# A fused causal conv and rational feed-forward kernel: x and w_in loaded by one DMA each, low parts of w_in made on TensorE

**Trace summary.** How to read it: one execution, slowest core, us unless ns; L and a number is a source line. 1 busy time by engine, 2 the same in 40 slices (tenths; PEclk the granted TensorE clock), 3 DMA queues, 4 the chain that set the end, 5 groups by cost and what they waited for, 6 DMA issues and landing times.

```text
span 1385.2 us, 19121 instructions
## 1 busy us (share of the span) xinstructions
PE 1308.2 (94%) x6912; PEld 1176.5 (85%) x6912; DVE 1201.6 (87%) x841; ACT 1256.8 (91%) x1030; POOL 1035.9 (75%) x672
## 2 busy tenths in 40 slices
PE   0279999999999999999999999999999999999997
PEld 0268989989998988999888899999889899988987
DVE  2979898899899889989898998988999898898875
ACT  0379999999999999999999999999999999999995
POOL 0969887788788778878887888877788887787210
PEclk9989999999999999999999999999999999999998
DMA  2435455544544554554454455545445455533432
GB/s 90 126 92 135 97 120 125 125 91 111 127 103 114 131 120 89 120 119 111 111 134 111 92 125 111 120 111 134 99 95 134 105 119 118 130 80 80 102 73 65
DMA packets 35486, 152.21 MB, mean 110 GB/s; under 512 B 3992, under 2 KB 10260, under 8 KB 35472
## 3 DMA queue, kind: packets, MB, share of 16 engines
q0 software_dynamic: 18432, 100.67, 36.9%
q1 hardware_dynamic: 16752, 51.36, 11.1%
q10 hardware_dynamic: 288, 0.00, 0.0%
HBM read 38.78 MB, written 12.58 MB: 37 GB/s over the span
## 4 chain that ended last, share of the span: by engine, by line
PE 90%; DVE 3%; SPq 3%; ACT 2%; DMA 1%; issue 1%; DVEq 0%; ACTq 0%
PE ops L690 47%; PE hps L680 41%; SPq L245 1%; PE hps L658 1%; PE hps L665 1%; DMA num<-in_moe_w_in 1%; SPq L254 1%; DVE gate L607 1%; ACT den L474 1%; ACT num L482 1%; ACT beta L477 1%; DVE gate L545 0%; DVE num L623 0%; SPq L257 0%; ACT den L455 0%
## 5 line engine op out<-in xcount | busy, mean ns | idle before, releaser
L690 PE MATMUL ops<-wo,gate 128*128 128x192 f32 x4096 | 701.7, 327 | 4.4 <-DVE gate L607 3.5
L690 PEld LDWEIGHTS ops<-wo,gate 128*128 128x128 f32 x4096 | 675.6, 190 | 31.1 <-issue 12.5
L623 DVE TENSOR_TENSOR num<-num,hps 128x1536 f32<-128x1536 f32 (+1 forms) x192 | 301.5, 1570 | 129.1 <-ACT num L482 129.0
L331 POOL TENSOR_TENSOR conv<-conv,prod 128x768 f32<-128x768 f32 (+2 forms) x192 | 396.2, 2064 | 15.0
L607 DVE SCALAR_TENSOR_TENSOR gate<-num,coef,den 128x1536 f32<-128x1536 f32 (+1 forms) x192 | 402.4, 2096 | 2.3 <-issue 1.4
L327 POOL TENSOR_TENSOR prod<-xwin,taps 128x768 f32<-128x768 f32 (+2 forms) x192 | 334.2, 1740 | 3.4
L626 DVE SCALAR_TENSOR_TENSOR num<-num,coef,hps 128x1536 f32<-128x1536 f32 (+1 forms) x192 | 314.2, 1636 | 6.8
L482 ACT ACTIVATE num<-hps,coef 128x1536 f32<-128x1536 f32 (+1 forms) x192 | 287.0, 1495 | 0.0
L350 POOL DMA_DIRECT2D den<-beta x128 | 112.7, 881 | 228.2 <-ACT beta L477 220.2
L458 ACT ACTIVATE den<-den 128x1536 f32<-128x1536 f32 (+1 forms) x192 | 258.6, 1347 | 5.2
L455 ACT ACTIVATE den<-den 128x1536 f32<-128x1536 f32 (+1 forms) x192 | 259.6, 1352 | 0.0
(11 more groups left out here) (50 smaller groups left out, 725.9 us busy)
## 6 DMA issues: line engine op xcount, KB each, us to landing
den<-beta POOLq DMA_DIRECT2D x128, 768.0 KB, 5.8
xwin<-in_x SPq DMA_DIRECT2D x30, 960.0 KB
out<-out_sb SPq DMA_DIRECT2D x32, 384.0 KB, 5.2
taps_raw<-in_weight_gen SPq DMA_DIRECT2D x32, 112.0 KB, 4.8
wo<-in_moe_w_out SPq DMA_DIRECT2D x1, 1536.0 KB, 15.1
num<-in_moe_w_in SPq DMA_DIRECT2D x2, 512.0 KB, 6.5
num<-in_moe_w_in SPq DMA_DIRECT2D x4, 256.0 KB, 9.0
xwin<-in_x SPq DMA_DIRECT2D x1, 768.0 KB
```

The lines of the kernel that those rows point to most:

```text
L331: pool.tensor_tensor(conv[parity][:, cols], conv[parity][:, cols], prod[k % 2][:, cols], ALU.add).then_inc(conv_steps, 1)
L623: dve.tensor_tensor(slot(num, g), slot(num, g), h_of(q), ALU.mult).then_inc(num2_ready, 1)
L690: last = pe.matmul(ops[:, j // 2, (j % 2) * D:(j % 2 + 1) * D], gate[:, g % GATE_RING, n * COLS + j * P:n * COLS + (j + 1) * P], wo[:, c, ...
```

**Timings so far.**

| | before |
|---|---|
| median of 3 runs | 1386.74 us |
| the profiled execution | 1387.04 us |
| its span in the trace | 1385.2 us |
| TensorE busy | 1308.2 us (94%) |
| ScalarE busy | 1256.8 us (91%) |
| VectorE busy | 1201.6 us (87%) |
| GpSimd busy | 1035.9 us (75%) |
| chain that ended last, share on TensorE | 90% |

**Task.**

```python
# x (4, 4096, 192), weight_gen (4, 4096, 8, 7), w_in (192, 2048), w_out (2048, 192), a (4,), b (2,), float32
w = np.exp(weight_gen - np.max(weight_gen, axis=-1, keepdims=True))
w = w / (np.sum(w, axis=-1, keepdims=True) + 1e-09)
x_pad = np.concatenate([np.zeros((B, K - 1, D)), x], axis=1)
x_unf = x_pad[:, idx, :].reshape(B, S, K, H, D // H)      # idx = arange(S)[:, None] + arange(K)
y = np.einsum('bshk,bskhg->bshg', w, x_unf).reshape(B * S, D)
h = y @ w_in
P = a[0] + a[1] * h + a[2] * h**2 + a[3] * h**3
Q = 1.0 + abs(b[0]) * abs(h) + abs(b[1]) * h**2
out = (P / (Q + 1e-6)) @ w_out
```

**Modification.** On the host, x is laid out as one row per partition with the 6 tokens before it in front (zeros at the start of a sequence), and w_in is stacked to 128 x 2 x 2048 with its last 64 rows twice. Every load of x, the first ones too, is then one DMA over all partitions, and w_in comes in four pieces of one DMA each. The first loads are queued in a new order. The low part of w_in is no longer subtracted on VectorE: for each piece TensorE adds w_in times the identity and the high part times minus the identity in PSUM, and ScalarE copies the sum out. The second tile's conv is computed by GpSimd alone, and its first transposes move from group 2 to group 4 of tile 0.

```diff
-FIRST_XT1 = 2
+FIRST_XT1 = 4
...
+    PIECES = 4
+    PIECE = FF // PIECES
...
+        WI_LO_BANKS = ((BANK0, BANK1), (0, 1), (3, 4))
+
+        def wi_lo_bank(piece, n):
+            if piece < len(WI_LO_BANKS):
+                return hps[:, WI_LO_BANKS[piece][n], :]
+            return ops[:, n, :]
...
-        DVE_HEADS = (22 * NH // 32, 12 * NH // 32)
-        SEQS = P // SEQ_PARTS
-        HALO_DMAS = SEQS
-
+        DVE_HEADS = 22 * NH // 32
...
-            def load_halo(n, tokens):
-
-                sp.wait_ge(halo_zero, n + 1)
-                for q in range(SEQS):
-                    rows = slice(q * SEQ_PARTS + 1, (q + 1) * SEQ_PARTS)
-                    sp.dma_start(xwin[n][rows, 0:tokens * D],
-                                 before(tokens)[rows.start - 1:rows.stop - 1, :]).then_inc(x_loaded[n], 16)
-
-            def load_wi(half):
-
-                units = slice(half * FF // 2, (half + 1) * FF // 2)
-                for to, frm in ((wi_stage[:, 0, units], w_in[0:P, units]),
-                                (wi_stage[0:D1, 1, units], w_in[P:D, units]),
-                                (wi_stage[D1:P, 1, units], w_in[P:D, units])):
-                    sp.dma_start(to, frm).then_inc(wi_loaded[half], 16)
+            def load_wi(piece):
+
+                units = slice(piece * PIECE, (piece + 1) * PIECE)
+                sp.dma_start(wi_stage[:, :, units], w_in[:, :, units]).then_inc(wi_loaded[piece], 16)
+
+            def load_x(s, parity):
+                sp.dma_start(xwin[parity][:, :],
+                             x_windows[:, bass.ds(s * ROW, (TOK + HALO) * D)]).then_inc(x_loaded[parity], 16)
 
             def load_taps(s, parity):
                 sp.dma_start(taps_raw[parity][:, :], taps_part[:, bass.ds(s * TAPW, TAPW)]).then_inc(taps_loaded[parity], 16)
 
-            ahead = HALO - TOK
-            sp.dma_start(taps_raw[0][:, :], taps_part[:, 0:TAPW]).then_inc(taps_loaded[0], 16)
-            sp.dma_start(taps_raw[1][:, :], taps_part[:, TAPW:2 * TAPW]).then_inc(taps_loaded[1], 16)
-            sp.dma_start(xwin[0][:, HALO * D:], x_part[:, 0:ROW]).then_inc(x_loaded[0], 16)
-            load_halo(0, HALO)
+            load_taps(0, 0)
+            load_taps(1, 1)
+            load_x(0, 0)
+            load_wi(0)
+            load_wi(1)
+            load_x(1, 1)
+            load_wi(2)
+            load_wi(3)
             sp.wait_ge(pre_sub, 1)
             load_taps(2, 0)
-            load_wi(0)
-            sp.dma_start(xwin[1][:, ahead * D:], x_part[:, 0:2 * ROW]).then_inc(x_loaded[1], 16)
-            load_halo(1, ahead)
-            load_wi(1)
-            sp.dma_start(wo[:, :, :], w_out.rearrange("(c p) d -> p c d", p=P)).then_inc(wo_loaded, 16)
-
-            def load_x(s, parity):
-                sp.dma_start(xwin[parity][:, :],
-                             x_part[:, bass.ds(s * ROW - HALO * D, (TOK + HALO) * D)]).then_inc(x_loaded[parity], 16)
-
             sp.wait_ge(pre_sub, 2)
             load_taps(3, 1)
+            sp.dma_start(wo[:, :, :], w_out.rearrange("(c p) d -> p c d", p=P)).then_inc(wo_loaded, 16)
             sp.wait_ge(conv_steps, CONV_STEPS)
             sp.wait_ge(conv_by_dve, CONV_STEPS)
             load_x(2, 0)
@@ -292,8 +281,6 @@
                     load_taps(t + 4, odd)
                 if more_x:
                     sp.wait_ge(conv_steps, CONV_STEPS * (t + 2))
-                    if first:
-                        sp.wait_ge(conv_by_dve, 2 * CONV_STEPS)
...
-            pool.memset(ident[:, :], 0.0).then_inc(ident_ready, 1)
-            pool.wait_ge(ident_ready, 1)
-            pool.affine_select(out=ident[:, :], in_=ident[:, :], compare_op=ALU.not_equal, fill=1.0, base=0,
-                               pattern=[[-1, P]], channel_multiplier=1).then_inc(ident_ready, 1)
+            for n, (matrix, value) in enumerate(((ident, 1.0), (minus_ident, -1.0))):
+                pool.memset(matrix[:, :], 0.0).then_inc(ident_ready, 1)
+                pool.wait_ge(ident_ready, 2 * n + 1)
+                pool.affine_select(out=matrix[:, :], in_=matrix[:, :], compare_op=ALU.not_equal, fill=value, base=0,
+                                   pattern=[[-1, P]], channel_multiplier=1).then_inc(ident_ready, 1)
...
                 pool.wait_ge(pre_taps, s + 1)
-                pool.wait_ge(halo_zero, 2)
-                pool.wait_ge(x_loaded[s], after_dmas(s, s, HALO_DMAS))
+                pool.wait_ge(x_loaded[s], after_dmas(s, s))
                 for n in range(CONV_STEPS):
-                    conv_step(s, n, s, s * CONV_STEPS, DVE_HEADS[s])
+                    conv_step(s, n, s, s * CONV_STEPS, DVE_HEADS if s == 0 else 0)
...
@@ -432,14 +419,31 @@
             act.activation(root[:, 0:1], absb[:, 1:2], ACT.Ln, bias=1e-30).then_inc(root_log, 1)
             act.wait_ge(root_log, 1)
             act.activation(root[:, 0:1], root[:, 0:1], ACT.Exp, scale=0.5).then_inc(root_guess, 1)
-            for half in range(2):
-                units = slice(half * FF // 2, (half + 1) * FF // 2)
-                act.wait_ge(wi_loaded[half], 3 * 16)
+            def wi_hi_piece(piece):
+
+                units = slice(piece * PIECE, (piece + 1) * PIECE)
+                act.wait_ge(wi_loaded[piece], 16)
                 act.activation(wi_hi[:, :, units], wi_stage[:, :, units], ACT.Copy).then_inc(wi_hi_ready, 1)
+
+            def wi_lo_piece(piece):
+
+                units = slice(piece * PIECE, (piece + 1) * PIECE)
+                for n in range(2):
+                    act.wait_ge(wi_lo_in_psum, 2 * piece + n + 1)
+                    act.activation(wi_lo[:, n, units], wi_lo_bank(piece, n), ACT.Copy).then_inc(wi_lo_ready, 1)
+
+            wi_hi_piece(0)
+            wi_hi_piece(1)
+            wi_lo_piece(0)
+            wi_hi_piece(2)
+            wi_lo_piece(1)
+            wi_hi_piece(3)
+            wi_lo_piece(2)
             hi_part1(0, 0, hps[:, BANK1, :])
             hi_part0(0, 0)
             act.wait_ge(pre_sub, 3)
             tap_exp(taps[0], pre_exp)
+            wi_lo_piece(3)
...
                     if first and q == 0:
-                        act.wait_ge(wi_lo_ready, 2)
+                        act.wait_ge(wi_lo_ready, 2 * PIECES)
...
-            dve.memset(xwin[0][:, 0:HALO * D], 0.0).then_inc(halo_zero, 1)
-            dve.memset(xwin[1][:, 0:(HALO - TOK) * D], 0.0).then_inc(halo_zero, 1)
...
-            def pre_conv(s):
-
-                count = DVE_HEADS[s]
-                cols = slice(0, count * HEAD_DIM)
-                done = s * CONV_STEPS
+            def pre_conv():
+
+                cols = slice(0, DVE_HEADS * HEAD_DIM)
 
                 def product(k):
-                    to = heads(dprod[k % 3]) if k else heads(conv[s])
-                    dve.tensor_tensor(to[:, 0:count, :], shifted(xwin[s], k)[:, 0:count, :],
-                                      tap(taps[s], k)[:, 0:count, :], ALU.mult).then_inc(conv_by_dve, 1)
-
-                dve.wait_ge(pre_taps, s + 1)
-                dve.wait_ge(x_loaded[s], after_dmas(s, s, HALO_DMAS))
+                    to = heads(dprod[k % 3]) if k else heads(conv[0])
+                    dve.tensor_tensor(to[:, 0:DVE_HEADS, :], shifted(xwin[0], k)[:, 0:DVE_HEADS, :],
+                                      tap(taps[0], k)[:, 0:DVE_HEADS, :], ALU.mult).then_inc(conv_by_dve, 1)
+
+                dve.wait_ge(pre_taps, 1)
+                dve.wait_ge(x_loaded[0], after_dmas(0, 0))
                 product(0)
                 product(1)
                 for k in range(1, TAPS):
                     if k + 1 < TAPS:
                         product(k + 1)
-                    dve.wait_ge(conv_by_dve, done + 2 * k)
-                    dve.tensor_tensor(conv[s][:, cols], conv[s][:, cols], dprod[k % 3][:, cols],
+                    dve.wait_ge(conv_by_dve, 2 * k)
+                    dve.tensor_tensor(conv[0][:, cols], conv[0][:, cols], dprod[k % 3][:, cols],
                                       ALU.add).then_inc(conv_by_dve, 1)
-
-            def wi_lo_half(half):
-
-                units = slice(half * FF // 2, (half + 1) * FF // 2)
-                dve.wait_ge(wi_hi_ready, half + 1)
-                dve.tensor_tensor(wi_lo[:, :, units], wi_stage[:, :, units], wi_hi[:, :, units].bitcast(F32),
-                                  ALU.subtract).then_inc(wi_lo_ready, 1)
...
-            dve.wait_ge(halo_zero, 2)
             pre_softmax_end(0, 0)
             pre_softmax_end(1, 1)
-            pre_conv(0)
+            pre_conv()
...
             dve.tensor_scalar(root[:, 2:3], root[:, 2:3], 0.5, None, ALU.mult).then_inc(root_ready, 1)
-            wi_lo_half(0)
             dve.wait_ge(conv_steps, CONV_STEPS)
             pre_softmax_start(2, 0)
             lo_part1(0, 0, hps[:, BANK1, :])
             lo_part0(0, 0)
-            wi_lo_half(1)
             pre_softmax_end(2, 0)
-            pre_conv(1)
...
@@ -611,10 +600,10 @@
                 for q in range(GROUPS):
                     i = GROUPS * t + q
```

(95 more changed lines are left out.)

**Forecast.** TensorE was taken to bound the running kernel, so the gain is idle time removed before its steady stretch: 22 + 7 - 2 = 27 us, giving 1359.5 us, with a range of 1352 to 1369 us.

**After the run.** New time over old: 0.9852, so faster.

The changed kernel takes 1365.51 us (median of 4 runs, 1364.39 to 1366.95), against 1386.59 us before: a ratio of 0.9852 with a 95% interval of 0.984 to 0.9864. That is 21.1 us less, where 27 us were forecast. Its profiled execution took 1365.68 us with a span of 1363.9 us.

The account below looks back on a forecast made before the run.

Parts of the forecast that it names:

- First product near 30 us, 22 us earlier: Start of tile 0 on TensorE: full-width loads let the first product start at 30 us, 22 us earlier.
- The DMA rate was estimated at 190 GB/s: First loads: 4.3 MB full-width from 2.5 us at about 190 GB/s, x there near 9 us.
- Another 7 us from VectorE free of the second conv: Tile 0's first group: VectorE finishes it 15 us after the first product instead of 21 us, another 7 us.
- Nothing for the transposes moved to group 4: Tile 1's first transposes, moved from group 2 to group 4 of tile 0: the forecast sum has no term.
- 2 us off for GpSimd: Second conv on GpSimd alone ends near 46 us, only 20 us ahead; waits to give up, so 2 us off.
- The identity matmuls: Sixteen on TensorE before the first product, mostly in idle time; the last four add about 3.5 us.
- The slower outcome: GpSimd hands TensorE the third conv late, costing a fraction of a microsecond per tile: 1392 us; chance of slower 0.02.

**Why the prediction was right on the side and the range, and short by a step it left out.**

**The main cause.** The kernel became 21.1 us faster (1386.59 to 1365.51 us) because its first loads no longer hold up the start. The halo rows of the first tile had been read by four DMAs of 31 rows each, and for 12 us one of the 16 DMA engines moved them at 26 GB/s; with one DMA over 128 partitions per load the rate is 371 GB/s. The first conv starts at 9.31 us instead of 31.99 us and the first product at 29.11 us instead of 52.19 us, and as TensorE is busy for 40 of 40 us in the steady part, the head start is kept to the end. With the loads alone changed, and the low parts of w_in and the share of the second conv left on VectorE, the kernel took 1365.38 us: the whole measured gain. How that gain splits between the layout of x, that of w_in and the new order of the loads is not shown, as no run changes one of them alone.

**First product near 30 us, 22 us earlier: right.** It came at 29.11 us, 23.1 us earlier. The DMA rate was estimated at 190 GB/s, from slices that shared the time with the narrow transfers, and measured nearly twice that from 6 us on. That x was there near 9 us all the same, as forecast, is luck: up to 6 us the rate was only 52 to 133 GB/s. The first conv, from 9.31 to 23.4 us, sets the point of the first product, and its end was placed at 22.5 us.

**Another 7 us from VectorE free of the second conv: right up to the third group, and more than forecast.** The forecast put the third group 15 us behind the first product in place of 21 us, which makes 6 us and not 7. It came 12.4 us behind it, at 41.48 us, 32.1 us ahead of before. But by tile 1 the lead was 20.1 us.

**Nothing for the transposes moved to group 4: the step that failed.** The change moves the first transposes of tile 1 from group 2 to group 4 of tile 0, and the sum of the prediction has no term for it. With them at group 3, and all else as changed, the kernel took 1359.23 us: the forecast of 1359.5 us. At group 4 they cost 6.3 us by this chain:
- GpSimd ends the second conv at 46.06 us and issues the accumulating DMA of group 0. The fourth load of x, which waits for the same conv, was issued 0.09 us after it. The DMA took 9.9 us; its median from 100 us on is 5.8 us.
- ScalarE waits for that DMA until 55.98 us, and only behind it works on group 3. The low part of tile 1's transposes is made behind group 3 on ScalarE and VectorE, at 67.17 us.
- TensorE stands 7.70 us in front of its first second product until then, as both use the same PSUM bank. The 24 matmuls behind that wait took 6.42 us, where another 24 of the same kind took 4.06 us at 83.76 us; the mean granted clock from 68 to 90 us was 0.90, and 1.00 from 160 to 200 us.

The chain can be shortened at other links too. With the fourth load of x held until the DMA had landed, ScalarE used the result at 51.79 us and the kernel took 1360.70 us. Both edits together gave 1359.40 us, no more than the earlier transposes alone, and TensorE then waited 4.2 us for the third conv.

**2 us off for GpSimd: not what failed.** The prediction saw that GpSimd, alone with the second conv, would end it near 46 us and be only 20 us ahead (46.06 us, against 66.48 us before), and took only 2 us off because it had waits to give up. In the changed kernel it could not: it waited 6.20 us for ScalarE until 81.84 us, which had waited for TensorE, and the lead at tile 1 stayed at 20.1 us. With the transposes at group 3 GpSimd ended the second conv no earlier (46.17 us), but tile 1 was 26.9 us ahead, so it did give up its waits.

With VectorE's share of the second conv put back and tile 1's transposes at group 2, and all else as changed, the kernel took 1359.92 us. So GpSimd alone (1359.23 us) and with VectorE's help (1359.92 us) are alike as long as the transposes come early; no run gives the share back and leaves the transposes at group 4.

**The identity matmuls** were priced at 3.5 us ahead of the first product, with no gain of their own beyond VectorE's time. The last four took the 3.0 us from 26.07 to 29.11 us, but the earlier ones also kept TensorE from the first transposes until 25.20 us, 1.8 us after the first conv. In all the product came 0.4 us later with them (29.11 us) than with the subtractions on VectorE (28.76 us). They paid elsewhere: with the low parts back on VectorE and the rest as changed the kernel took 1368.46 us, 3 us more, as the subtractions slowed GpSimd's conv steps to 2.40 and 2.68 us. With the second conv shared they gave 5.5 us (1365.38 to 1359.92 us).

**The slower outcome did not arise.** GpSimd late with the third conv cost TensorE a wait of 1.84 us, once, ahead of tile 1, and no wait up to 230 us behind it.

By these runs the loads earn 20.8 us and the identity matmuls 5.5 us, and the second conv on GpSimd with the transposes at group 4 gives 5.6 us back. That the first two together come to the forecast 27 us is in part luck, as the forecast had no gain of this size from the identity matmuls.

**What to carry to other kernels.**

Read the DMA busy share together with the rate: a share of one sixteenth over many microseconds is a transfer that runs on one engine, and the loads that span all partitions were worth 20.8 us here, more than all the shuffling of work behind them. When a change moves a step to a later place in an engine's program, follow the chain through the new place: the transposes two groups later looked free, and put a DMA, ScalarE and VectorE ahead of TensorE's next product for 6.3 us. And an early wait can be free: with 11.8 us at the third group the kernel took 1359.92 us, with 6.0 us there 1359.23 us, because the long chain ran beside it.

**What the runs showed of the hardware that was not expected.**

- VectorE and GpSimd slow each other with two-input operations on SBUF. Two subtractions of 128x1024 took 4.95 us beside GpSimd's conv, where one of 128x2048 took 2.28 us in the kernel before, and GpSimd's 128x768 steps went from 1.54 and 1.82 us to 2.40 and 2.68 us. In the kernel before it was GpSimd alone that waited: its 128x480 sum that began together with the 2.28 us subtraction took 3.34 us, and the same sum before it 1.20 us.

```profile
50.53 1.20 POOL L331 TENSOR_TENSOR conv<-conv,prod 128x480 f32<-128x480 f32 x1
...
52.92 2.28 DVE L563 TENSOR_TENSOR wi_lo<-num,wi_hi 128x2048 fp32r<-128x2048 f32 x1
...
52.92 3.34 POOL L331 TENSOR_TENSOR conv<-conv,prod 128x480 f32<-128x480 f32 x1
```

  The Trainium skill, "SBUF — State Buffer", section "Who interferes with whom", says that a VectorE instruction with two SBUF inputs contends with a GpSimd instruction that reads SBUF, and that this contention is an exclusive lock. The trace agrees: the 128x480 sum was lengthened by 2.1 us, nearly the whole subtraction.
- A load issued from SyncE 0.09 us behind an accumulating DMA of GpSimd went with a DMA of 9.9 us in place of the usual 5.8 us. With the load held back ScalarE had the result 4.2 us earlier. Between 46 and 56 us both shared the DMA engines.
- The full-width first loads ran at 371 GB/s over 15 us, while the kernel before never held more than 356 GB/s in one 1.5 us slice of its first 60 us.
